# A first byte of its own for each block's streamed rows, in a fused attention and gated feed-forward kernel

**Trace summary.** One profiled execution on the slowest core, in us unless ns is written; L12 is line 12 of the kernel. 1 busy time (PEld: TensorE's weight loads), 2 busy tenths in 40 slices (PEclk: granted clock), 3 DMA queues, 4 the chain that ended last, 5 costly groups with the idle time before them and its releaser, 6 DMA issues.

```text
span 1584.6 us, 37693 instructions
## 1 busy us (share of the span) xinstructions
PE 1579.9 (100%) x15584; PEld 1559.3 (98%) x15584; DVE 1392.3 (88%) x1959; ACT 1167.4 (74%) x2009; POOL 4.5 (0%) x14
## 2 busy tenths in 40 slices
PE   9999999999999999999999999999999999999999
PEld 8999999999999999999999999999999999999998
DVE  8898888899988888889998888888999888888888
ACT  8777767778776767678776777777877667777777
POOL 0000000000000000000000000000000000000000
PEclk9999999999999999999999999999999999999999
DMA  4100000112000000011210000001210000000000
GB/s 155 46 19 31 13 19 31 53 45 65 20 27 19 31 13 19 30 53 46 66 34 13 19 30 13 19 31 54 64 52 22 12 32 14 19 32 14 17 20 31
DMA packets 29770, 53.16 MB, mean 34 GB/s; under 512 B 2720, under 2 KB 19744, under 8 KB 29600
## 3 DMA queue, kind: packets, MB, share of 16 engines
q1 hardware_dynamic: 29600, 50.76, 9.8%
HBM read 37.89 MB, written 12.85 MB: 32 GB/s over the span
## 4 chain that ended last, share of the span: by engine, by line
PE 99%; DMA 0%; DVE 0%; SPq 0%; ACT 0%; issue 0%
PE ps_av L510 50%; PE ps_h L540 16%; PE ps_y L566 16%; PE ps_s L426 12%; PE ps_y L510 2%; PE ps_y L609 1%; PE ps_s L609 0%; PE ps_y L540 0%; DMA raw<-first_all 0%; PE ps_s L467 0%; PE ps_h L426 0%; PE ps_s L459 0%; PE ps_h L586 0%; PE ps_s L464 0%; PE ps_av L426 0%; PE ps_y L482 0%
## 5 line engine op out<-in xcount | busy, mean ns | idle before, releaser
L697 ACT ACTIVATE attn<-ps_s 128x448 f32<-128x448 f32 (+2 forms) x650 | 318.3, 542 | 374.3 <-PE ps_s L426 371.1
L908 DVE SCALAR_TENSOR_TENSOR attn<-ps_s,attn 128x448 f32<-128x448 f32 (+2 forms) x650 | 374.7, 618 | 120.0 <-ACT attn L697 118.4
L510 PE MATMUL ps_av<-attn_hi,v_lo 64*128 64x448 f32 (+2 forms) x2646 | 440.3, 359 | 0.0
L510 PE MATMUL ps_av<-attn_hi,v_hi 64*128 64x448 f32 (+2 forms) x2646 | 440.1, 359 | 0.1
L510 PE MATMUL ps_av<-attn_lo,v_hi 64*128 64x448 f32 (+2 forms) x2646 | 439.7, 359 | 0.0
L929 DVE TENSOR_TENSOR attn_lo<-attn,attn_hi 128x896 fp32r<-128x896 f32 (+3 forms) x363 | 382.4, 1053 | 55.8 <-ACT attn_hi L706 32.2
L706 ACT ACTIVATE attn_hi<-attn 128x896 fp32r<-128x896 f32 (+3 forms) x363 | 336.0, 926 | 0.9 <-DVE attn L908 0.9
L510 PEld LDWEIGHTS ps_av<-attn_hi,v_hi 64*128 64x128 f32 x2646 | 318.7, 184 | 2.5 <-PE ps_av L510 0.3
L510 PEld LDWEIGHTS ps_av<-attn_lo,v_hi 64*128 64x128 f32 x2646 | 318.8, 184 | 2.3 <-DVE attn_lo L929 0.4
L510 PEld LDWEIGHTS ps_av<-attn_hi,v_lo 64*128 64x128 f32 x2646 | 318.8, 184 | 1.9
L426 PE MATMUL ps_s<-z_mv,z_hi 64*128 64x448 f32 (+2 forms) x1296 | 277.0, 359 | 0.0
(11 more groups left out here) (137 smaller groups left out, 1889.8 us busy)
## 6 DMA issues: line engine op xcount, KB each, us to landing
u_sb<-u_win SPq DMA_DIRECT2D x24, 448.0 KB, 3.8
out<-y_sb SPq DMA_DIRECT2D x21, 448.0 KB, 2.9
raw<-v_all SPq DMA_DIRECT2D x36, 256.0 KB, 2.8
raw<-first_all SPq DMA_DIRECT2D x23, 256.0 KB, 2.7
z_raw<-z_win SPq DMA_DIRECT2D x23, 224.0 KB, 3.8
raw<-z_all SPq DMA_DIRECT2D x9, 256.0 KB, 3.4
u_sb<-u_win SPq DMA_DIRECT2D x3, 512.0 KB, 4.1
out<-y_sb SPq DMA_DIRECT2D x3, 512.0 KB, 2.6
```

The source lines that it names most:

```text
L510: done = mm(av_bank(n)[:, c, 0:WIDTHS[n]], v[rows, j * MODEL + c * P:j * MODEL + (c + 1) * P], a[rows, 2 * slot(n, p) + e, 0:WIDTHS[n]], s ...
L697: act.activation(attn[:, slot(n, p), e, 0:WIDTHS[n]], scores_bank(n, p)[:, e, 0:WIDTHS[n]], ACT.Relu, scale=1.0 / SEQ / SEQ).then_inc(relu ...
L908: dve.scalar_tensor_tensor(a, scores_bank(n, p)[:, e, 0:WIDTHS[n]], 0.0, a, ALU.max, ALU.mult).then_inc(attn_ready, 1)
```

**Old kernel.**

| what | value |
|---|---|
| time, median of 2 runs | 1586.38 us (1586.27 to 1586.48) |
| span of the profiled execution | 1584.6 us |
| TensorE matmul (PE) busy | 1579.9 us, 100% of the span, 15584 instructions |
| TensorE weight load (PEld) busy | 1559.3 us, 98% |
| VectorE (DVE) busy | 1392.3 us, 88% |
| ScalarE (ACT) busy | 1167.4 us, 74% |
| share of PE in the chain that ended last | 99% |
| granted TensorE clock, mean | 1.000 |

**Task.**

```python
scores = (1.0 / S) * np.matmul(z, z.transpose(0, 2, 1))
attn = np.maximum(scores, 0.0) ** 2
x = u * np.matmul(attn, v)
h = np.maximum(x @ w_in, 0.0)
conv_out = sum(conv_w[k] * hp[:, k:k + S, :] for k in range(3))   # hp: h with one zero row at each end
y = (h * (1.0 / (1.0 + np.exp(-conv_out)))) @ w_out
```

**Patch.** Each tile of streamed rows gets room for 64 words more, and a list of 28 views of it, one for each block, which begin at 0 to 64 words (0 to 256 bytes). Whoever writes or reads the tile for block `n` takes view `n`; `x` and gated tiles, which are used while the next block streams, take the next block's view. The last two blocks' gated parts keep their place. Instructions, their order, waits and row pitch stay as they were.

```diff
+REACH = 64
+FIRST_WORD = (16, 0, 1, 2, 3, 4, 6, 8, 10, 12, 14, 20, 24, 28, 32, 36, 40, 48, 56, 60, 64, 16, 16, 16, 18, 22, 26, 16)
...
         def shifted(name, rows, columns):
-            return sb(name, [P, SHIFT + rows * columns], F32R)[:, SHIFT:].rearrange("p (r k) -> p r k", r=rows)
+            tile = sb(name, [P, rows * columns + REACH], F32R)
+            return [tile[:, first:first + rows * columns].rearrange("p (r k) -> p r k", r=rows) for first in FIRST_WORD]
...
-        z_mv = sb("z_mv", [P, SHIFT + 4 * PITCH], F32R)[:, SHIFT:].rearrange("p (b r k) -> p b r k", b=2, r=2)
+        z_mv = shifted("z_mv", 4, PITCH)
...
+        def due_of(m):
+
+            return min(m + 1, BLOCKS - 1)
...
             if m < BLOCKS - 2:
-                return g_hi, g_lo
+                return g_hi[m + 1], g_lo[m + 1]
...
-                        done = mm(scores_bank(n, p)[:, e, 0:WIDTHS[n]], w[rows, at:at + P], z_mv[rows, n % 2, z, 0:WIDTHS[n]],
+                        done = mm(scores_bank(n, p)[:, e, 0:WIDTHS[n]], w[rows, at:at + P], z_mv[n][rows, n % 2 * 2 + z, 0:WIDTHS[n]],
...
-                for k, (v, a) in enumerate(((v_hi, attn_hi), (v_lo, attn_hi), (v_hi, attn_lo))):
+                for k, (v, a) in enumerate(((v_hi, attn_hi[n]), (v_lo, attn_hi[n]), (v_hi, attn_lo[n]))):
...
-                for w, x in ((w_hi, x_hi), (w_lo, x_hi), (w_hi, x_lo)):
+                hi, lo = x_hi[due_of(m)], x_lo[due_of(m)]
+                for w, x in ((w_hi, hi), (w_lo, hi), (w_hi, lo)):
...
-                act.activation(attn_hi[:, at:at + k, 0:WIDTHS[n]], attn[:, slot(n, p), 0:k, 0:WIDTHS[n]], ACT.Copy
+                act.activation(attn_hi[n][:, at:at + k, 0:WIDTHS[n]], attn[:, slot(n, p), 0:k, 0:WIDTHS[n]], ACT.Copy
...
-                dve.tensor_tensor(attn_lo[:, at:at + k, cols], attn[:, slot(n, p), 0:k, cols],
-                                  attn_hi[:, at:at + k, cols].bitcast(F32), ALU.subtract).then_inc(attn_split, 1)
+                dve.tensor_tensor(attn_lo[n][:, at:at + k, cols], attn[:, slot(n, p), 0:k, cols],
+                                  attn_hi[n][:, at:at + k, cols].bitcast(F32), ALU.subtract).then_inc(attn_split, 1)
```

More of the change, by code:

```diff
@@ L447, in first_scores @@
                     for e, rows in enumerate((UPPER, LOWER)):
-                        done = mm(ps_s[:, e, cols], w[rows, 0:P], z_mv[rows, 0, z, cols], start=k == 0, stop=k == 2)
+                        done = mm(ps_s[:, e, cols], w[rows, 0:P], z_mv[0][rows, z, cols], start=k == 0, stop=k == 2)
                         if k == 2:
@@ L458, in high @@
                 def high():
-                    mm(ps_s[:, 0, cols], z_hi[one, tile], z_mv[one, n % 2, 0, cols], start=True, stop=True
+                    mm(ps_s[:, 0, cols], z_hi[one, tile], z_mv[n][one, n % 2 * 2, cols], start=True, stop=True
                        ).then_inc(last_high_ready, 1)
@@ L463, in last_scores @@
                     high()
-                mm(ps_s[:, 1, cols], z_hi[two, tile], z_mv[two, n % 2, 1, cols], start=True, stop=False)
+                mm(ps_s[:, 1, cols], z_hi[two, tile], z_mv[n][two, n % 2 * 2 + 1, cols], start=True, stop=False)
                 if one == LOWER:
                     high()
-                mm(ps_s[:, 1, cols], z_lo[two, tile], z_mv[two, n % 2, 0, cols], start=False, stop=True
+                mm(ps_s[:, 1, cols], z_lo[two, tile], z_mv[n][two, n % 2 * 2, cols], start=False, stop=True
                    ).then_inc(scores_ready, 1)
@@ L475, in attend_first @@
                     pe.wait_ge((half_rounded, attn_rounded)[e], 1)
-                    for k, (v, a) in enumerate(((v_hi, attn_hi), (v_lo, attn_hi), (v_hi, attn_lo))):
+                    for k, (v, a) in enumerate(((v_hi, attn_hi[0]), (v_lo, attn_hi[0]), (v_hi, attn_lo[0]))):
                         if e == 0 and k == 1:
@@ L584, in up @@
                         at = c * FF + (2 * F + e) * P
-                        for w, x in ((w_hi, x_hi), (w_hi, x_lo), (w_lo, x_hi)):
+                        for w, x in ((w_hi, hi), (w_hi, lo), (w_lo, hi)):
                             done = mm(up_bank(F)[:, e, 0:WIDTHS[m]], w[:, at:at + P], x[:, c, 0:WIDTHS[m]],
@@ L661, in split_window @@
                 act.wait_ge(z_loaded, n * 16 + 16)
-                act.activation(z_mv[:, n % 2, 0, 0:WIDTHS[n]], z_raw[:, 0:WIDTHS[n]], ACT.Copy).then_inc(z_rounded, 1)
+                act.activation(z_mv[n][:, n % 2 * 2, 0:WIDTHS[n]], z_raw[:, 0:WIDTHS[n]], ACT.Copy).then_inc(z_rounded, 1)
             def round_piece(b, g):
@@ L711, in round_half @@
                 act.wait_ge(attn_ready, e + 1)
-                act.activation(attn_hi[:, e, 0:WIDTHS[0]], attn[:, 0, e, 0:WIDTHS[0]], ACT.Copy
+                act.activation(attn_hi[0][:, e, 0:WIDTHS[0]], attn[:, 0, e, 0:WIDTHS[0]], ACT.Copy
                                ).then_inc((half_rounded, attn_rounded)[e], 1)
@@ L717, in round_x @@
                 act.wait_ge(x_ready, m * CM + CM)
-                act.activation(x_hi[:, :, 0:WIDTHS[m]], x_sb[:, :, 0:WIDTHS[m]], ACT.Copy).then_inc(x_rounded, 1)
+                act.activation(x_hi[due_of(m)][:, :, 0:WIDTHS[m]], x_sb[:, :, 0:WIDTHS[m]], ACT.Copy).then_inc(x_rounded, 1)
             def carry_h(m, F):
@@ L938, in split_half @@
                 dve.wait_ge((half_rounded, attn_rounded)[e], 1)
-                dve.tensor_tensor(attn_lo[:, e, 0:WIDTHS[0]], attn[:, 0, e, 0:WIDTHS[0]],
-                                  attn_hi[:, e, 0:WIDTHS[0]].bitcast(F32), ALU.subtract
+                dve.tensor_tensor(attn_lo[0][:, e, 0:WIDTHS[0]], attn[:, 0, e, 0:WIDTHS[0]],
+                                  attn_hi[0][:, e, 0:WIDTHS[0]].bitcast(F32), ALU.subtract
                                   ).then_inc((half_split, attn_split)[e], 1)
@@ L954, in split_x @@
                 cols = slice(0, WIDTHS[m])
-                dve.tensor_tensor(x_lo[:, :, cols], x_sb[:, :, cols], x_hi[:, :, cols].bitcast(F32), ALU.subtract
+                dve.tensor_tensor(x_lo[due_of(m)][:, :, cols], x_sb[:, :, cols], x_hi[due_of(m)][:, :, cols].bitcast(F32), ALU.subtract
                                   ).then_inc(x_split, 1)
@@ L1003, in split_window @@
                 cols = slice(0, WIDTHS[n])
-                dve.tensor_tensor(z_mv[:, n % 2, 1, cols], z_raw[:, cols], z_mv[:, n % 2, 0, cols].bitcast(F32), ALU.subtract
+                dve.tensor_tensor(z_mv[n][:, n % 2 * 2 + 1, cols], z_raw[:, cols], z_mv[n][:, n % 2 * 2, cols].bitcast(F32), ALU.subtract
                                   ).then_inc(z_split, 1)
```

**After the run.** The kernel now needs 1.6% more time.

The changed kernel takes 1611.99 us (1611.80 to 1612.19, 2 runs) against 1586.38 us: 1.0162 times as long, 95% interval 1.0133 to 1.0192. It is slower by 25.6 us, which is under 2%.

A forecast was written before the change was run, and what follows sets the result against it. TensorE's matmuls were taken to bound the kernel everywhere. A free start gave 1586 us, an assumed 7 ns per off-64-byte start added 38 us for 1624; a smaller dependence, about 0.8%, gave 1598 us, range 1583 to 1640.

The forecast's parts named there:

- What bounds the kernel: Whole kernel: TensorE's matmuls are busy 1579.9 of 1584.6 us, so any change in one streamed matmul's cost reaches the end in full.
- The writers have slack: VectorE and ScalarE writing streamed tiles: VectorE's split waits 55.8 us, ScalarE is 74% busy; slack absorbs a few per cent more.
- Little to win: Streamed matmuls: 448 columns at 0.44 ns explain about 198 of 200 ns, leaving little for a better first byte.
- The size: Moved blocks: between a free start, 1586 us, and the full assumed cost, 1624 us, it took 1598 us.
- a smaller dependence, about 0.8% on average: Streamed reads at moved starts: a cost between free and the full 3.5% per off-64-byte start, giving 1598 us.
- The direction and the range: Kernel time: predicted 1598 us, range 1583 to 1640; chances faster 0.03, same 0.71, slower 0.26.
- The rule behind the assumption: Streams starting off a 64-byte multiple, 19 of 28 blocks: one more group of 16 columns, 7 ns in 200, 38 us.

**Why the prediction was wrong.**

**What bounds the kernel: right.** It said that TensorE's matmuls fill the span and that a change in the cost of one reaches the end in full. The blocks with a moved start grew by 25.7 us in sum, and the kernel by 25.6.

**The writers have slack: right.** It said that odd starts would not hurt through VectorE and ScalarE. VectorE's split took 1054 ns after and 1053 before; and with all stores left at word 16 and only TensorE's read moved to word 1 in 19 blocks the kernel still took 1627.0 us against 1586.1.

**The main cause** is thus the place from which TensorE reads the streamed rows: from most first bytes other than word 16 (64 bytes behind a multiple of 256), pairs of 448-column matmuls, one on each half of the array, start up to about 207 ns apart instead of 200, with no added wait and at a granted clock of 1.00. With the rows begun at word 1 in the tiles of attention times `v` alone, in 19 blocks, those matmuls started every 207 ns a pair and the others next to them every 200, and the kernel took 1605.4 us against 1586.7.

**Little to win: right.** It read from 0.44 ns a column, about 198 of the 200 ns of a pair, that no start could be much better. No word came out below 200 ns a pair.

**The size: the step that failed.** The prediction made an assumption of 7 ns for each start off a 64-byte multiple, one more group of 16 columns, 38 us in all, and then took "a smaller dependence, about 0.8% on average", 11.6 us (0.73% of 1586), for 1598 us, without a row for the cut. The 7 ns came close to the price of a bad start: word 1 took 206.5 and 206.7 ns in two blocks, and with it in 19 blocks the kernel took 1624.7 us, against 1624 in the prediction. That was luck in part, as the assumption behind it does not hold. The mean that it was cut to was too low. Over the 23 moved blocks, which take 1298 us before, 25.7 us are 2.0%, or 4 ns a pair; over the kernel 25.6 us or 1.6%, 2.2 times what was forecast. The direction and the range held, the middle did not.

**The rule behind the assumption was wrong too.** Multiples of 64 bytes are not free: words 0, 32 and 48 took 203.3, 204.1 and 202.3 ns. Nor are all others dear: word 3 took 200.3 ns in two different blocks. A rule by 64-byte lines does not explain that, and why one word is dear and another free stays open. The Trainium skill, "SBUF — State Buffer", section "Door 1: The DMA port swizzle", describes 16-byte lines with a penalty for each access that crosses to a new one. By that rule alone, starts at multiples of 4 words would be alike; here words 4, 8, 12 and 28 took 200.9, 206.0, 202.9 and 206.4 ns, so the lines do not account for the prices.

**The price is not a property of the byte alone.** With the same words dealt to other blocks, 14 of 20 kept their price within 0.6 ns, but word 40 went from 200.9 to 205.4 and word 2 from 205.5 to 201.5. With the streams left at word 16 and the weights moved by 15 words the kernel took 1614.6 us, five blocks at 200.0 ns and eleven at about 206 with the same first bytes; the two stretches differ in the time by which one half trails the other, 51 against 16 ns in most blocks. With word 1 in 19 blocks, two blocks in which the halves start 92 and 95 ns apart took 210.0 ns a pair, and five with 70 ns took 206.7. So the price changes along with the time between the halves, though by no single rule (two late blocks of the run with moved weights were near 200 ns at a distance of 90); that this time is the cause is argued from this, not shown, as no run set it by itself. The Trainium skill, "SBUF — State Buffer", section "Who interferes with whom", gives TensorE independent read ports for the streamed operand and the weights. No run here looks at the ports. The weights' place did change the time, while a weight load kept its median of 184 ns.

No row of before could give the mean, as all of them had one start. They bounded what a start could win, not what it could cost: the 38 us came of the assumption, and the blocks at 210.0 ns with word 1 show that even 7 ns is no upper bound. The 11.6 us were a guess, and the wide range was the honest part.

**What to carry to other kernels.**

Where matmuls follow each other without a gap, the first byte of the streamed rows is a parameter like a tile size: here it was worth up to 3.4% of each matmul, and 5% in some blocks (207 and 210 ns against 200), hidden in the busy time and in no wait, and it shows in the distance between starts. Choose a start by running the whole kernel with it, streams and weights placed as they will stay, since a price taken from one block need not hold in the next; streams 64 bytes and weights 0 bytes behind a multiple of 256 gave 200 to 201 ns in every whole block of 448 columns behind the first here. A trace in which something never varies can't size its effect; a forecast of it needs a run that varies it.

**What the runs showed of the hardware that was not expected.**

- The first byte of a streamed fp32r operand changes TensorE's pace: 200 ns a pair of 448-column matmuls at word 16, 206.7 at word 1, and 210.0 in some blocks with word 1.
- Prices are settled states more than noise: whole blocks keep 206.7 or 210.0 ns with word 1, and 200.0 or about 206 with the weights moved, and a kernel goes over from one to the other between blocks that have the same first bytes.
- The place of the weights matters as well: moved by 60 bytes, with the streams at word 16 and some other tiles packed anew, they cost 28.5 us, while blocks 1 to 6 lost nothing.
